# V laid out by the host and loaded in one transfer of 116 rows, loads issued step by step, and the route decided on VectorE

**Profile.** How to read it: one execution, slowest core, us unless ns; L and a number is a source line. 1 busy time by engine, 2 the same in 40 slices (tenths; PEclk the granted TensorE clock), 3 DMA queues, 4 the chain that set the end, 5 groups by cost and what they waited for, 6 DMA issues and landing times.

```text
span 500.7 us, 8553 instructions
## 1 busy us (share of the span) xinstructions
PE 486.8 (97%) x3320; PEld 414.4 (83%) x3320; DVE 261.6 (52%) x686; ACT 143.1 (29%) x363; POOL 184.3 (37%) x261
## 2 busy tenths in 40 slices
PE   6999899999999999999999999999999999999997
PEld 5877677889898989898888888888888888888885
DVE  5988686768584757564344433433433343343341
ACT  3786675342414232332111111121111112111112
POOL 5677786999996020203999400000000000000000
PEclk8999899999999999999999999999999999999999
DMA  5999850060000000082000000020000002000002
GB/s 148 291 259 226 184 171 1 1 253 1 2 1 0 1 2 1 6 329 86 0 1 0 0 2 0 1 84 1 0 0 1 0 2 84 1 0 2 0 0 85
DMA packets 17210, 27.91 MB, mean 56 GB/s; under 512 B 1488, under 2 KB 8208, under 8 KB 17168
## 3 DMA queue, kind: packets, MB, share of 16 engines
q1 hardware_dynamic: 16352, 26.95, 18.6%
q10 hardware_dynamic: 816, 0.39, 0.3%
HBM read 24.20 MB, written 3.15 MB: 55 GB/s over the span
## 4 chain that ended last, share of the span: by engine, by line
PE 90%; DVE 4%; issue 2%; ACT 2%; POOL 1%; POOLq 0%; DVEq 0%; ACTq 0%
PE bank L695 26%; PE bank L677 26%; PE bank L575 12%; PE bank L602 12%; PE bank L534 5%; PE bank L517 5%; PE bank L500 3%; PE bank L587 2%; ACT pr L724 1%; DVE stats L1080 1%; DVE solu L1073 1%; ACT eb L805 0%; DVE b_nmx L1061 0%; DVE lnl L1111 0%; DVE corr L1098 0%
## 5 line engine op out<-in xcount | busy, mean ns | idle before, releaser
L1160 DVE TENSOR_SCALAR gw<-bank,acol 128x512 f32<-128x512 f32 x48 | 36.0, 750 | 158.6 <-PE bank L677 158.6
L876 ACT ACTIVATE gh<-gw 128x512 fp32r<-128x512 f32 x48 | 30.4, 633 | 216.2 <-DVE gw L1162 216.2
L677 PE MATMUL bank<-xh,w1h 128*128 128x512 f32 x192 | 74.9, 390 | 0.0
L677 PE MATMUL bank<-xl,w1h 128*128 128x512 f32 x192 | 74.7, 389 | 0.0
L677 PE MATMUL bank<-xh,w1l 128*128 128x512 f32 x192 | 74.7, 389 | 0.0
L695 PE MATMUL bank<-w2h,gh 128*128 128x512 f32 x192 | 74.7, 389 | 0.0
L695 PE MATMUL bank<-w2l,gh 128*128 128x512 f32 x192 | 74.7, 389 | 0.0
L695 PE MATMUL bank<-w2h,gl 128*128 128x512 f32 x192 | 74.7, 389 | 0.0
L602 PE MATMUL bank<-lnh,woh 128*128 128x256 f32 x192 | 54.4, 283 | 0.1
L602 PE MATMUL bank<-lnl,woh 128*128 128x256 f32 x192 | 54.3, 283 | 0.0
L602 PE MATMUL bank<-lnh,wol 128*128 128x256 f32 x192 | 54.3, 283 | 0.0
(11 more groups left out here) (99 smaller groups left out, 825.1 us busy)
## 6 DMA issues: line engine op xcount, KB each, us to landing
w_raw<-in_moe_w_in SPq DMA_DIRECT2D x4, 1024.0 KB, 6.5
w_raw<-in_moe_w_out SPq DMA_DIRECT2D x4, 1024.0 KB, 9.2
vw<-in_v SPq DMA_DIRECT2D x8, 384.0 KB
out<-ostg SPq DMA_DIRECT2D x12, 256.0 KB, 2.1
qT<-in_q SPq DMA_DIRECT2D x7, 384.0 KB, 12.1
kT<-in_k SPq DMA_DIRECT2D x7, 384.0 KB, 14.3
wi_raw<-in_moe_w_in SPq DMA_DIRECT2D x4, 512.0 KB, 10.6
wo_raw<-in_moe_w_out SPq DMA_DIRECT2D x4, 512.0 KB, 6.5
```

The costliest lines, as they stand in the source:

```text
L677: last = nc.tensor.matmul(gps[n % 4], w[:, q, kk, P * c:P * (c + 1)], x, start=(kk == 0 and w is w1h and x is hi), stop=(kk == KD - 1 and ...
L876: nc.scalar.activation(gh[n % GRING][:, :], gw[:, n % 2, :], ACT.Copy).then_inc(gh_ready, 1)
L1160: nc.vector.tensor_scalar(dst, src, 0.0, acol[:, f:f + 1], ALU.min, ALU.mult).then_inc(gneg_done, 1)
```

**Old kernel.**

| what | value |
|---|---|
| time, median of 3 runs | 502.03 us (502.0 to 503.25) |
| the profiled execution | 502.61 us, span 500.7 us |
| PE busy | 486.8 us (97% of the span) |
| DVE, ACT, POOL busy | 261.6, 143.1, 184.3 us |
| DMA | 27.91 MB in 17210 packets |
| a pair's v | three transfers: 240 KB, 24 KB, 384 KB |

**Computes.**

```python
scores = q @ k.T / sqrt(D)
keep = is_global | is_local          # key < n_global; 0 <= row - key < n_local
scores = where(keep, scores - slope[h] * dist, -1e9)
x = softmax(scores) @ v              # heads side by side: x is (1536, 512)

h = x @ w_in                         # 512 -> 1024
solu = h * softmax(h)
x = (layernorm(solu) * g_ln) @ w_out # 1024 -> 512

h = x @ w1                           # 512 -> 2048
out = where(h > 0, h, alpha * h) @ w2
```

**Change tried.** The host writes v of each pair as 116 rows of 6 tiles, with the rows of the tile before and the global rows in place (zeros ahead of the first tile). `load_v` becomes one transfer of 116 rows x 6 KB, and the memset of `vw` goes. SyncE now waits for the scores of each step and issues one or two loads with it: v of pair u at step 3u, q and k of pair u+2 at step 3u+1, a quarter of w_in at step 3u+2 (pairs 0 to 3), the quarters of w_out at the last four steps. The route is computed by four small VectorE operations right after `lim`, ahead of the tables, instead of five GpSimd operations. The memory of the general path (not taken here) follows the new layout.

```diff
@@ SyncE
-                vu = v[u, :, :, :, :]
-                r = BEFORE[0] // 2
-                sp.dma_start(vw[0:r, par, 1:TILES, :, :], vu[HALF - r:HALF, 0:TILES - 1, :, :])\
-                  .then_inc(v_in[par], 16)
-                sp.dma_start(vw[r:r + GLOB // 2, par, :, :, :],
-                             vu[0:GLOB // 2, 0:1, :, :].to_broadcast([GLOB // 2, TILES, 2, P])).then_inc(v_in[par], 16)
-                sp.dma_start(vw[r + GLOB // 2:ROWS, par, :, :, :], vu).then_inc(v_in[par], 16)
+                sp.dma_start(vw[0:ROWS, par, :, :, :], v[u, :, :, :, :]).then_inc(v_in[par], 16)
...
-            sp.wait_ge(s_done, 1)
-            load_v(0)
-            load_weights(wi_raw, w_in, wi_in, 0)
-            for u in range(1, PAIRS):
-                if u + 1 < PAIRS:
-                    load_qk(u + 1)
-                load_v(u)
-                if u < PARTS:
+
+            for m in range(STEPS):
+                sp.wait_ge(s_done, m + 1)
+                u, part = divmod(m, PER_PAIR)
+                if part == 0:
+                    load_v(u)
+                if part == 1 and u + 2 < PAIRS:
+                    load_qk(u + 2)
+                if part == 2 and u < PARTS:
                     load_weights(wi_raw, w_in, wi_in, u)
-            sp.dma_start(gcol[:, :], g_ln).then_inc(vec_in, 16)
-            sp.dma_start(acol[:, :], alpha).then_inc(vec_in, 16)
-            for n in range(PARTS):
-                load_weights(wo_raw, w_out, wo_in, n)
+                if part == 2 and u == PARTS:
+                    sp.dma_start(gcol[:, :], g_ln).then_inc(vec_in, 16)
+                    sp.dma_start(acol[:, :], alpha).then_inc(vec_in, 16)
+                if m >= STEPS - PARTS:
+                    load_weights(wo_raw, w_out, wo_in, m - STEPS + PARTS)
@@ GpSimd
-            route_of_limits()
@@ TensorE, values(m)
-                    pe.wait_ge(v_in[par], 48 * (u // DEEP + 1))
+                    pe.wait_ge(v_in[par], 16 * (u // DEEP + 1))
@@ VectorE, at the end of limits()
+                nc.vector.tensor_scalar(clamped[:, 0:1], lim[:, 0:1], 1.0, float(LOCAL_MAX), ALU.max, ALU.min)
+                nc.vector.tensor_scalar(clamped[:, 1:2], lim[:, 1:2], 0.0, float(GLOB), ALU.max, ALU.min)\
+                    .then_inc(route_step, 1)
+                dve.wait_ge(route_step, 1)
+                nc.vector.tensor_tensor(beyond[:, :], clamped[:, :], lim[:, :], ALU.not_equal).then_inc(route_step, 1)
+                dve.wait_ge(route_step, 2)
+                nc.vector.tensor_tensor(route[:, :], beyond[:, 0:1], beyond[:, 1:2], ALU.max).then_inc(route_ready, 1)
...
-            nc.vector.memset(vw[0:BEFORE[0] // 2, :, 0, :, :], 0.0)
@@ host
-            a = _np.ascontiguousarray(a)
+            rows = _np.zeros((b * h // 2, 116) + a.shape[2:], a.dtype)
+            rows[:, 0:48, 1:] = a[:, 16:64, :-1]
+            rows[:, 48:52] = a[:, 0:4, 0:1]
+            rows[:, 52:116] = a
+            a = rows
```

More of the change, by code:

```diff
@@ L98, in attention_then_two_mlps @@
         clamped = small("clamped", [P, 2])
-        in_reach = small("in_reach", [P, 2])
+        beyond = small("beyond", [P, 2])
         route = small("route", [P, 1], i32)
@@ L762, in general_pair @@
                     act.dma_start(g_v[e:P:2, :].rearrange("p (t j d) -> p t j d", t=TILES, j=2),
-                                  v[bass.ds(u, 1), :, :, :, D * e:D * (e + 1)].rearrange("u p t j d -> p (u t) j d"))\
+                                  v[bass.ds(u, 1), ROWS - HALF:ROWS, :, :, D * e:D * (e + 1)].rearrange("u p t j d -> p (u t) j d"))\
                        .then_inc(g_in, 16)
```

**Effect.** Slower: a run takes 1.9% more time than it did.

| | before | after |
|---|---|---|
| time, median | 502.1 us (502.0 to 503.25) | 511.34 us (510.91 to 513.43) |
| profiled execution's span | 500.7 us | 509.1 us |

The change makes the kernel slower: the ratio of times is 1.0187, 95% interval 1.0155 to 1.0219, or 9.2 us by the medians.

The account below looks back on a forecast made before the run. TensorE was taken to set the end, with v loads on four DMA engines making it wait: 7 x 7.7 + 6 x 2.6 + 4 x 1.4 = 75 us from about 11, landing at 86 or past 90; 12 us lost, 514 us, range 501 to 526.

Parts of the forecast that it names:

- Four engines: v transfer: 116 rows run on four DMA engines at 23 GB/s each, so a v takes 7.7 us instead of 1.9.
- When v of pair 6 lands: Loads up to v of pair 6: 75 us of work begun at about 11, landing at 86, or past 90.
- The size: Whole kernel: 12 us lost, 514 us predicted; slower was given 0.79.
- an earlier start: Start of TensorE's scores: route ready at about 5.5 us instead of 7.6, scores some 1.5 us earlier.
- the case that the rows go to all engines: v transfer: rows dealt to 16 engines, v lands in 2 us, 498 us in all; faster given 0.17.
- The rival of late issue: v loads, rival set for the two-transfer run: issued with each step's scores, v still late, 508 to 512 us; no chance given.

**Why the prediction was right.**

The main cause of the measured outcome: v of a pair in one transfer of 116 rows moves on four of the 16 DMA engines. With the same change and v in two transfers, of 112 and 4 rows, the kernel took 493.77 us instead of 511.34; with one transfer of 128 rows, zeros at the end, 493.87.

**Four engines.** The forecast took v to run on four engines because 116 is divisible by 4 and not by 8 or 16. It holds: while only v moves the share of the 16 engines is flat at 0.25, with 104 GB/s. The Trainium skill, "DMA: Bandwidth & Descriptors", section "Why a DMA increments its semaphore by 16 and not by 1", gives the rule as the largest number up to 16 that divides the slowest dimension of both sides, thus 4; the trace agrees, with that 0.25, and so do 112 and 128 rows, which make the waits vanish.

**When v of pair 6 lands.** The forecast added up what the four engines have to carry, from 11 us on: 7.7 us for each of seven v, 2.6 us for the q and k of each of six pairs and 1.4 us for each quarter of w_in, which gave 86 us. The product of pair 6 started at 86.47 us, straight from its wait. The mechanism holds: the four engines hardly ever ran dry, for in windows of 1 us the DMA share was never under 0.21 from 10 to 88 us. That the sum came so close is in part luck, since small errors cancel. Where v moves alone an engine did 26 GB/s, not 23, so a v by itself takes about 6.9 us, and with that figure the sum would give about 80. While other loads moved, a row took longer: by the records of the packets the seven v took 56 us of the four engines (54 in the sum), a pair's q and k 2.8 us and a quarter of w_in 1.9, and the first v began at 8.7 us instead of 11. These packets overlap a little (the flat share was up to 0.27), so they do not add up exactly.

**The size.** The forecast said 12 us lost; 9.2 were measured, and 9.0 is the delay of pair 6's product (86.47 against 77.49). The 12 were put between the 86 of the sum and a landing past 90 us, should q and k go slower; they were only a little slower, and the sum itself would have given 8.5 us against the product's 77.5, or 10 against the 76 of an earlier start.

**What is in the net figure.** It is a loss of about 17 us less a gain of about 8. The loss is what the one transfer costs in the changed kernel: 511.34 - 493.77 = 17.6 us; the product of pair 6 starts at 86.47 us with it and at 69.03 us with v in two transfers. On TensorE 11.9 us of that are waits for v. Most of the rest is the half clock behind the waits: the products that took 1.49 to 1.98 us instead of 1.09 and the scores that took 0.95 to 1.40 instead of 0.80 add up to some 5.5 us in the trace. That is how TensorE spent the time, and not a second cause: the four engines were hardly ever free, so at full clock TensorE would most likely have waited longer for the same v. No run tried it.

The gain, 502.07 - 493.77 = 8.3 us, was forecast as 498 us for the case that the rows go to all engines, 4 us too little. The route on VectorE alone brought 502.07 down to 498.32 us, with runs from 495.28 to 500.78; the scores start 2.1 us sooner, not 1.5, since TensorE goes from the warm-up almost straight to the scores, 6.96 against 9.09 us. The other 4.5 us go with the remaining parts, the loads paced by the steps and the new layout; with v in 112 and 4 rows the trace has 0.8 us of "issue" stalls after 15 us (stalls that nothing in the profile ends) where the trace before had 4.65. Which of these two parts removes them was not tried. Early issue alone does not bring them: with the loads issued early in the old order and v as one transfer of 116 rows, 0.7 us of them were left after 15 us, at a DMA share of 0.59 in 15 to 55 us where the kernel before had 1.07.

**The rival of late issue**, that v comes late because its load now waits for the scores of its own step, is out on both sides: v issued that late but on 16 engines (112 and 4 rows, or 128) made TensorE wait for nothing, and v issued early but as 116 rows, in the kernel otherwise as before, took 512.61 us.

**What to carry to other kernels.**

Before merging transfers into one, look at the row count of the merged one: three transfers of 48, 4 and 64 rows were better than one of 116, and padding to 128 rows or giving the last 4 a transfer of their own removed every wait for v. In a profile, look for a DMA share that stays flat at a simple fraction while an engine waits for data: here 0.25 was the mark of a transfer on four engines, and the 0.54 of a longer stretch only looked like spare bandwidth. Where one load's queue sets the pace, as here, time won elsewhere turns into longer waits, so judge the other parts with the slow transfer out of the way. A change that is slower as a whole can hold good parts, so take out the one with the bad term before dropping the rest.

**What the runs showed of the hardware that was not expected.**

- Four of the six waits for v on TensorE (1.97, 1.39, 2.96 and 2.87 us, not those of 1.25 and 1.44) were followed by stretches at a granted clock of 0.50, in which the products and scores took some 5.5 us more than at 1.00.
- With early issue, the kernel before ran from 500.75 to 505.45 us over 13 runs and the one with the route alone from 495.28 to 500.78 over 10; with paced loads and v in 112 and 4 rows four runs lay within 0.04 us (493.76 to 493.80). In 15 to 55 us the DMA share was 1.07 before, and 0.84 with the paced loads in 112 and 4 rows. That the full queues cause the "issue" stalls and with them the scatter is a guess that no run of its own tests, and it is not the whole of the scatter: the kernel after spread by 2.5 us over 4 runs (510.91 to 513.43) at a share of 0.57.
- What the stalls wait for is open. In the trace before, the four between 28 and 55 us (0.20, 0.87, 0.94 and 2.27 us) each end 1.5 to 1.7 us after a 16 KB packet of the queue that the page calls "instruction" has landed (it ends at 26.5, 34.9, 43.3 and 53.1 us). That points to code that was loaded late behind the data; it is not shown.
